# Slot-stage weight loads in other rooms and order, and products of zeros in TensorE's waits

## The chip, the core and the metric

One core of a Trainium2 chip runs the whole program. The metric is the device time of one execution in microseconds (us). The engines are PE (TensorE, the matrix engine; PEld are its weight loads), DVE (VectorE), ACT (ScalarE), POOL (GpSimd) and SP (SyncE, which only issues DMA transfers here). They run side by side and meet at semaphores. PE runs at one of two clocks, 1.2 or 2.4 GHz; the profile prints the granted clock as a share of the higher one, 0.50 or 1.00.

## The reference

Three layers follow one another on 14336 rows of 192 numbers (4 sequences of 3584). First a short convolution over 7 rows with 8 sets of weights. Then a mixture of experts over slots:

```python
logits = x @ phi                                  # 14336 x 32 slots, 4 of each of 8 experts
d = softmax over the rows (logits)
slot_input = (d.T @ x).reshape(8, 4, 192)
for e in range(8):
    h = np.maximum(slot_input[e] @ w1[e], 0.0)    # 4 x 1024
    slot_out[e] = h @ w2[e]                       # 4 x 192
x = (softmax over the slots (logits)) @ slot_out
```

Then a mixture of 8 experts of which each row takes two, those with the largest noisy logits:

```python
logits = x @ w_gate
noisy = logits + np.log1p(np.exp(x @ w_noise)) * noise
# the two largest of each row, softmax over the two, and for each expert e with its rows:
h = np.maximum(x[mask] @ w1[e], 0.0)
out[mask] += top2_w * (h @ w2[e])
```

All weights come as 32-bit numbers: per expert and layer a w1 of 192 x 1024 and a w2 of 1024 x 192, 768 KB each.

## The kernel before

The order of the work is written by hand: each engine has one list of instructions, and semaphores are waited for by name. Up to about 129 us the convolution and the slot logits run in 14 steps over the rows (`cv_ps` counts convolution products, `lg_ps` the logits' steps), while the second weights of the top-2 layer are scaled and split into halves (`w2_lo` counts the low halves, which DVE makes at L956; the room of the matrix is free then). Then comes the part that the change touches.

*The slot stage.* PE multiplies the slots' inputs with the first matrices of the 8 slot experts in four pairs (L1614, 8 products in 32-bit numbers for a pair, each done in two passes; `w1s_used` counts the experts done). ACT rectifies the sum (L789), PE turns it (L1621), DVE spreads it into `h_t` (L1070), and PE multiplies it with the second matrices of the 8 experts (L1633; `so_ps` counts the experts done). In between, `quads(q)` (L1597) turns the softmaxed slot weights of 16 x 128 rows, seven groups in all; ACT lays each group out (`c_rows_dense`, L775) and DVE copies it out (`turned_c`, L1061). DVE copies the result (L1090), PE turns it (L1638, `sot_ps`), DVE copies it in four places (L1094), PE multiplies it with the gate weights (L1645), and DVE spreads those into `gate_bd` (L1097).

*The loads.* Each matrix has a "room", a piece of on-chip memory that held something else: `stage1` is cut into r1 and r2, `x_ring` (the convolution's input) into x1 and x2, and so on; the profile names a room by its tile (`stage`, `x_ring`, `gate_room`, `cv_room`, `a_room`). SP issues the loads in a fixed order, each after a wait until its room is free: `load_w1` (L435) and `load_w2` (L438) for the slot experts, and at L518 the first matrices of the top-2 layer again, which PE multiplies with the slot outputs after the gate logits (`slot_matrices`, L1665). A wait at the head of SP's list holds back all issues behind it. First matrices have 96 partitions, second ones 128.

*From the gate logits to the lookups.* The gate logits (L1654) are seven groups of four products in 32-bit numbers, in two passes each, 128 x 64 wide, each with a weight load of its own. DVE copies five groups out (L1123), ACT two, and DVE and ACT make the noisy logits and the two largest of each row. ACT sums each pair's slot matrix (L811), DVE takes the largest (L1103), PE spreads it over the partitions (L1672). PE then counts classes (L1677) and works out each row's place in the lists of expert pairs (L1681 to L1731, in half precision up to L1692); ACT (L819, L820) and DVE (L1226, L1231, L1236) take part. The lookups (L1739) run in a loop of 14 groups. `tab_ps` tells DVE that the table is done; POOL then gathers the rows, ACT and DVE scale them, and PE begins the pair blocks: turning the gates (L1754), first products (L1764), second ones (L1785 and L1789). The blocks take the rest of the time, from 243 us on.

*Names.* `keep_clock` is new in the change; nothing in the kernel before runs products for their own sake.

Of the kernel before, what the change touches and what calls it, by code (L numbers as in the profile page):

```python
# [41 lines left out]
def soft_then_top2_moe(nc, x, weight, phi, s_w1, s_w2, w_gate, w_noise, noise, t_w1, t_w2, out, pay):  # L42
# [28 lines left out]
    QUADS_H = 3  # L71
# [6 lines left out]
    CR = 8  # L78
    T2_ORDER = (4, 5, 6, 7, 2, 3, 0, 1)
# [14 lines left out]
    with ExitStack() as ctx:  # L94
# [106 lines left out]
        cut = [3 * 4 * P]  # L201
        h_t = carve(FJ * E * (NS + SL)).rearrange("p (j x) -> p j x", j=FJ)
        so_rows = carve(D)
        cut = [4 * F]
        h_rows = carve(BANK)
# [49 lines left out]
        x1, x2 = ring[:, 4 * F:6 * F], ring[:, 2 * F:4 * F]  # L255
# [151 lines left out]
        def _(sp):  # L407
# [87 lines left out]
            load_w2(4)  # L495
            sp.wait_ge(w2_lo, 8)
            load_w2(3)
            sp.wait_ge(w1s_used, 4)
            load_w2(5)
            sp.wait_ge(w1s_used, 6)  # L500
            load_w2(6)
            load_w2(7)
            for e in range(E):
                if e == 0:
                    sp.wait_ge(w1s_used, E)
                elif e == 1:
                    sp.wait_ge(so_ps, 2)
                elif e == 2:
                    sp.wait_ge(so_ps, 4)
                elif e == 4:  # L510
                    sp.wait_ge(so_ps, 5)
                elif e == 5:
                    sp.wait_ge(so_ps, 6)
# [164 lines left out]
        def _(act):  # L678
# [106 lines left out]
            for q in range(2, 5):  # L785
                c_rows_dense(q)
# [4 lines left out]
            for q in range(5, QGROUPS):  # L791
# [90 lines left out]
        def _(dve):  # L882
# [179 lines left out]
            for q in range(QUADS_H):  # L1062
                turned_c(q)
# [10 lines left out]
            for q in range(QUADS_H, QGROUPS):  # L1074
# [374 lines left out]
        def _(pe):  # L1449
# [149 lines left out]
            for e in range(0, E, 2):  # L1599
                if e == E - 2:  # L1600
                    for q in range(QUADS_H):
                        quads(q)
                    pe.wait_ge(hilo_ready, 1)
                    for x in range(2):
# [273 lines left out]
```

## Time and profile before

| | us |
|---|---|
| median of 3 runs (lowest, highest) | 845.34 (844.66, 845.76) |
| profiled execution, its own time | 845.18 |
| span in the profile, first to last instruction | 843.3 |
| PE busy | 790.8 (94%) |
| DVE busy | 637.3 (76%) |
| ACT busy | 480.8 (57%) |
| mean granted clock | 0.953 |

The profile lists, for a stretch of time, how long each engine was busy, the clock granted to PE, the busy share of the 16 DMA engines and what they moved; in order of time, what each engine ran, with the idle time before it and what ended that; and for SP when each transfer was issued. A busy PE is not a PE at its peak: a matrix product at 1.2 GHz is as busy as one at 2.4. Idle time of an engine that nobody waits for costs nothing.

### The profile page before, as it was taken

To read this page: it belongs to the slowest core of one execution; us is meant where nothing else is said; L and a number is where in the kernel's file an instruction comes from. 1 tells how busy PE (TensorE), PEld (TensorE's weight loads), DVE (VectorE), ACT (ScalarE), POOL (GpSimd) and SP (SyncE) were. 2 spreads that over 40 slices of the span, in tenths; PEclk is the share of its full clock that TensorE was granted. 3 is DMA by queue.
4 is the path that set the end of the run, shared out by engine and by line. 5 is a ranking of instruction groups with operands and counts; after the bars stand their busy time and mean duration, and the time that the engine had idled before them with its cause. 6 is when DMAs were issued, how large, how long until landed. Compare 5 with 4: busy or idle time off the path is not lost. (4 is left out here: it accounts for less than half of the span.)

```text
span 843.3 us, 25471 instructions
## 1 busy us (share of the span) xinstructions
PE 790.8 (94%) x7467; PEld 583.1 (69%) x7468; DVE 637.3 (76%) x1628; ACT 480.8 (57%) x1060; POOL 354.7 (42%) x396
## 2 busy tenths in 40 slices
PE   4999987867969999999999999999999999999994
PEld 3555552734447888777777777777777777777773
DVE  6787776598958888877777777777777777777772
ACT  2566565133635555556666666666666666666662
POOL 7000001001033333345666666666666566666642
PEclk9999997765879999999999999999999999999998
DMA  9999969945022333334444445444444444444441
GB/s 246 271 293 327 336 187 257 279 120 160 11 72 80 88 98 84 92 106 116 108 114 108 112 108 117 109 110 111 112 107 114 116 108 112 107 116 105 118 110 19
DMA packets 98723, 115.21 MB, mean 137 GB/s; under 512 B 13088, under 2 KB 71824, under 8 KB 98544
## 3 DMA queue, kind: packets, MB, share of 16 engines
q1 hardware_dynamic: 80512, 97.59, 40.8%
q0 software_dynamic: 17536, 16.91, 12.1%
q8 instruction: 30, 0.49, 0.3%
q14 instruction: 21, 0.17, 0.1%
q10 hardware_dynamic: 624, 0.04, 0.0%
HBM read 39.74 MB, written 27.77 MB: 80 GB/s over the span
## 5 line engine op out<-in xcount | busy, mean ns | idle before, releaser
L1785 PE MATMUL ps<-w2hl,x_ring 128*128 x1848 | 339.3, 326 | 0.0
L841 ACT ACTIVATE x_ring<-ps 128x512 f16<-128x512 f32 x462 | 250.7, 595 | 107.8 <-PE ps L1764 104.9
L1386 DVE SCALAR_TENSOR_TENSOR x_ring<-ps,x_ring 128x512 f16<-128x512 f32 x462 | 297.2, 685 | 17.5 <-ACT x_ring L841 13.7
L637 POOL DMA_INDIRECT stage<-pay_rows,row_id x146 | 142.6, 976 | 247.1 <-PE ps L1764 189.5
L1785 PEld LDWEIGHTS ps<-w2hl,x_ring 128*128 128x128 f16 x1848 | 171.0, 98 | 90.9 <-issue 1.0
L651 POOL DMA_INDIRECT out_rows<-x_ring,row_out x146 | 182.5, 1250 | 58.3 <-issue 42.5
L1789 PE MATMUL ps<-w2hl,x_ring 128*128 x1848 | 190.6, 246 | 1.0 <-DVE x_ring L1386 1.0
L1789 PEld LDWEIGHTS ps<-w2hl,x_ring 128*128 128x128 f16 x1848 | 159.7, 98 | 31.5 <-DVE x_ring L1386 1.6
L1764 PE MATMUL ps<-c,x_ring 96*128 96x128 f16 x1848 | 142.4, 220 | 0.5 <-DVE c L1379 0.5
L847 ACT ACTIVATE x_ring<-ps,scl 128x192 f32<-128x192 f32 x146 | 61.4, 420 | 116.0 <-PE ps L1789 116.0
L1764 PEld LDWEIGHTS ps<-c,x_ring 96*128 96x128 f16 x1848 | 120.6, 98 | 0.9 <-issue 0.7
L1379 DVE COPY c<-ps 96x256 f16<-96x256 f16 (+1 forms) x146 | 37.9, 259 | 98.1 <-PE ps L1754 97.0
L1396 DVE SCALAR_TENSOR_TENSOR x_ring<-ps,scl,x_ring 128x192 f32<-128x192 f32 x146 | 60.4, 413 | 16.0 <-ACT x_ring L847 13.5
L858 ACT ACTIVATE stage<-stage 128x64 f16<-128x64 f32 x170 | 49.7, 347 | 8.6 <-DMA stage<-pay_rows,row_id 8.6
L621 POOL TENSOR_TENSOR cg<-cg,rst 128x256 f32<-128x256 f32 x14 | 10.1, 722 | 105.2 <-DVE rst L974 105.2
L1754 PE MATMUL ps<-ident,stage 128*96 128x128 f16 x231 | 37.3, 221 | 5.9 <-DVE stage L1404 5.9
L1459 PE MATMUL ps<-x_ring,cv_room 128*128 128x384 f32 x104 | 41.7, 499 | 0.0
L1404 DVE SCALAR_TENSOR_TENSOR stage<-stage 128x32 f16<-128x32 f32 x170 | 34.6, 244 | 3.8 <-ACT stage L858 3.8
L697 ACT ACTIVATE w2hl<-ps,w_st 128x384 f32<-128x384 f32 x28 | 14.7, 576 | 29.3 <-PE ps L1471 29.3
L1739 PE MATMUL ps<-stage 128*128 128x278 f16 x112 | 28.3, 431 | 2.7 <-ACT stage L829 2.7
L1485 PEld LDWEIGHTS ps<-ident,w2hl 128*96 128x96 f32 x224 | 23.8, 126 | 7.4 <-issue 6.5
L916 DVE TENSOR_SCALAR w2hl<-ps,w_st 128x384 f32<-128x384 f32 x28 | 16.6, 615 | 16.3 <-PE ps L1471 16.0
(352 smaller groups left out, 704.3 us busy)
## 6 DMA issues: line engine op xcount, KB each, us to landing
x_ring<-a_room SPq DMA_DIRECT2D x231, 192.0 KB
out_rows<-zero SPq DMA_DIRECT2D x14, 768.0 KB, 8.4
stage<-in_moe_w SPq DMA_DIRECT2D x13, 768.0 KB, 8.0
x_ring<-in_x SPq DMA_DIRECT2D x6, 1536.0 KB, 11.7
a_room<-in_moe_w SPq DMA_DIRECT2D x8, 768.0 KB, 9.3
x_ring<-in_moe_w SPq DMA_DIRECT2D x5, 768.0 KB, 12.7
stage<-pay_rows,row_id POOLq DMA_INDIRECT x146, 2.8
out_rows<-x_ring,row_out POOLq DMA_INDIRECT x146, 2.3
```

What stands on the lines that cost most here:

```text
L637: g.indirect_dma_start(crow[:, n % CR, :], None, pay[:, :], bass.IndirectOffsetOnAxis(ap=row_id[:, n:n + 1], axis=0)).then_inc(g_in[n % CR ...
L651: g.indirect_dma_start(out[:, :], bass.IndirectOffsetOnAxis(ap=row_out[:, n:n + 1], axis=0), y[:, n % 4, :], None, **added).then_inc(y_out ...
L841: a.activation(hh[:, m % 2, 4 * half:4 * half + 4, :].rearrange("p j q -> p (j q)"), ps[:, 2 + 2 * (m % 2) + half, :], ACT.Relu).then_inc( ...
L847: a.activation(y_lo[:, b % 2, :], ps[:, 6 + b % 2, D:2 * D], ACT.Copy, scale=sc(SC_UN)).then_inc(ylo_ready, 1)
L858: last = a.activation(csp[:, b % 4, k, 0:2, :], crow[:, b % CR, 0:NS].unsqueeze(1).to_broadcast([P, 2, NS]), ACT.Copy, scale=gate)
L1379: v.tensor_copy(c3[:, b % 2, 0:n, :].rearrange("p k q -> p (k q)"), ps[0:KS, 0, 0:n * P // 2].bitcast(F16)).then_inc(c3_ready, 1)
L1386: last = v.scalar_tensor_tensor(hl[:, m % 2, 4 * half:4 * half + 4, :].rearrange("p j q -> p (j q)"), ps[:, 2 + 2 * (m % 2) + half, :], 0. ...
L1396: v.scalar_tensor_tensor(y[:, b % 4, :], ps[:, 6 + b % 2, 0:D], sc(SC_UN), y_lo[:, b % 2, :], ALU.mult, ALU.add).then_inc(y_ready, 1)
L1459: t_.matmul(ps[:, cv_bank(r, g), 0:COLS], toep[:, h, :], x_ring[:, s % 2, :, h * GRP:(h + 1) * GRP], start=True, stop=False, skip_group_ch ...
L1764: mm = t_.matmul(ps[:, 2 + 2 * (m % 2) + j // 4, (j % 4) * P:(j % 4 + 1) * P], a3_blk[:, m % 4, j * P:(j + 1) * P], c3[:, b % 2, k, :], st ...
L1785: t_.matmul(ps[:, 6 + b % 2, 0:2 * D], hh[:, m % 2, j, :], w, start=k == 0 and j == 0, stop=False)
L1789: mm = t_.matmul(ps[:, 6 + b % 2, 0:D], hl[:, m % 2, j, :], w, start=False, stop=final and j == FJ - 1)
```

## The change

The loads get other rooms and another order. Expert 7's first matrix goes to x0, the head of `x_ring`, instead of r1, and is issued right after the convolution's last product. The second matrices of experts 4 to 7 move to r1, r2, x1 and gr2; PE multiplies the second matrices in the order 0, 1, 4, 5, 2, 6, 3, 7. `h_t`, `h_rows` and `so_rows` move to other places, and the first matrices of the top-2 layer go to other rooms and wait for other counts. Since x0 overlaps the places of the first turned groups, all of `quads` moves behind the last pair of first-layer products; DVE copies one group ahead of spreading `h_t` instead of three, and ACT lays groups 2 to 4 out after the rectification instead of ahead of it.

`keep_clock(n, bank)` runs n products of a 128 x 128 block of zeros with 384 columns of zeros, in half precision, into a bank that nobody reads. They stand ahead of the waits for DVE around L1638, L1645 and L1654 (3, 3 and 4), two after each group of gate logits, 10 and 14 around the product that spreads the largest sum, and 34 after the lookups.

```diff
-        w1_rooms = [r1, r2, x1, x2, gr2, cv1, gr1, r1]
-        w1_again_rooms = [r1, stage2[:, 0:2 * F], a3_f[:, 0:2 * F], a3_f[:, 2 * F:4 * F], r2, x1, cv1, x2]
+        w1_rooms = [r1, r2, x1, x2, gr2, cv1, gr1, x0]
+        w1_again_rooms = [cv1, stage2[:, 0:2 * F], r1, r2, a3_f[:, 0:2 * F], a3_f[:, 2 * F:4 * F], x1, x2]
...
-        w2_rooms = t2_rooms + [r2[:, 0:W2N], x1[:, 2 * F - W2N:2 * F], gr2[:, 0:W2N], cv1[:, 0:W2N]]
+        w2_rooms = t2_rooms + [r1[:, 0:W2N], r2[:, 0:W2N], x1[:, 2 * F - W2N:2 * F], gr2[:, 0:W2N]]
...
             load_w1(5)
+            load_w1(7)
+            sp.wait_ge(w2_lo, 5)
+            load_w2(0)
             sp.wait_ge(lg_ps, STEPS)
             load_w1(6)
-            for e in range(3):
-                sp.wait_ge(w2_lo, 5 + e)
-                load_w2(e)
+            sp.wait_ge(w2_lo, 6)
+            load_w2(1)
             sp.wait_ge(w1s_used, 2)
-            load_w1(7)
             load_w2(4)
...
             for e in range(E):
-                if e == 0:
-                    sp.wait_ge(w1s_used, E)
-                elif e == 1:
+                if e == 1:
                     sp.wait_ge(so_ps, 2)
...
             for e in range(0, E, 2):
-                if e == E - 2:
-                    for q in range(QUADS_H):
-                        quads(q)
...
+            def keep_clock(n, bank):
+
+                for _ in range(n):
+                    t_.matmul(ps[:, bank, 0:2 * D], zero16[:, 0:P], zero16[:, 0:2 * D], start=True, stop=True,
+                              skip_group_check=True)
+            keep_clock(3, 1)
             pe.wait_ge(sor_ready, 1)
...
+                keep_clock(2, 1)
             def slot_matrices(i):
...
+            keep_clock(10, 4)
             pe.wait_ge(part_max, E + 1)
...
+            keep_clock(14, 4)
             pe.wait_ge(gl_late, 2)
...
             pe.nop().then_inc(tab_ps, 1)
+            keep_clock(34, 1)
```

SP's queue from the end of the convolution to the first load of the top-2 layer; `96x2x1024` is a first matrix, `128x8x192` a second one. Before:

```order
L435 DMA cv_room<-in_moe_w 96x2x1024
L435 DMA gate_room<-in_moe_w 96x2x1024 [waits lg_ps]
L438 DMA stage<-in_moe_w 128x8x192 [waits w2_lo] x2
L438 DMA a_room<-in_moe_w 128x8x192 [waits w2_lo]
L435 DMA stage<-in_moe_w 96x2x1024 [waits w1s_used]
L438 DMA stage<-in_moe_w 128x8x192
L438 DMA a_room<-in_moe_w 128x8x192 [waits w2_lo]
L438 DMA x_ring<-in_moe_w 128x8x192 [waits w1s_used]
L438 DMA gate_room<-in_moe_w 128x8x192 [waits w1s_used]
L438 DMA cv_room<-in_moe_w 128x8x192
L518 DMA stage<-in_moe_w 96x2x1024 [waits w1s_used]
```

Now:

```order
L435 DMA cv_room<-in_moe_w 96x2x1024
L435 DMA x_ring<-in_moe_w 96x2x1024
L438 DMA stage<-in_moe_w 128x8x192 [waits w2_lo]
L435 DMA gate_room<-in_moe_w 96x2x1024 [waits lg_ps]
L438 DMA stage<-in_moe_w 128x8x192 [waits w2_lo]
L438 DMA stage<-in_moe_w 128x8x192 [waits w1s_used]
L438 DMA stage<-in_moe_w 128x8x192
L438 DMA a_room<-in_moe_w 128x8x192 [waits w2_lo]
L438 DMA x_ring<-in_moe_w 128x8x192 [waits w1s_used]
L438 DMA a_room<-in_moe_w 128x8x192 [waits w2_lo]
L438 DMA gate_room<-in_moe_w 128x8x192 [waits w1s_used]
L519 DMA cv_room<-in_moe_w 96x2x1024
```

The first matrix to `x_ring` (expert 7) stands ahead of the wait for the logits, where `stage` stood behind three second matrices; one second matrix moved ahead of `gate_room` (expert 6), and the first load of the top-2 layer has no wait left.

PE around the last pair of first-layer products, `slot_in` being the slots' inputs and `ident` the identity used to turn. Before, with line 1614 for the pair and 1633 for the second matrices:

```order
L1597 MATMUL ps<-ident,cv_room 128x128 x4
L1605 MATMUL ps<-ident,cls_m 28x28 x2
L1614 MATMUL ps<-gate_room,slot_in 32x512 x2
L1614 MATMUL ps<-stage,slot_in 32x512 x2
L1614 MATMUL ps<-gate_room,slot_in 32x512 x2
L1614 MATMUL ps<-stage,slot_in 32x512 x2
L1597 MATMUL ps<-ident,stage 128x128 x4
L1621 MATMUL ps<-ident,x_ring 128x128 x4
L1597 MATMUL ps<-ident,cv_room 128x128 x4
L1633 MATMUL ps<-stage,x_ring 32x192 x8
```

Now, where these lines are 1604 and 1628:

```order
L1604 MATMUL ps<-gate_room,slot_in 32x512 x2
L1604 MATMUL ps<-x_ring,slot_in 32x512 x2
L1595 MATMUL ps<-ident,cv_room 128x128 x4
L1611 MATMUL ps<-ident,stage 128x128 x4
L1595 MATMUL ps<-ident,stage 128x128 x4
L1616 MATMUL ps<-ident,cls_m 28x28 x2
L1628 MATMUL ps<-stage,x_ring 32x192 x8
L1595 MATMUL ps<-ident,cv_room 128x128 x4
L1628 MATMUL ps<-stage,x_ring 32x192 x8
L1595 MATMUL ps<-ident,stage 128x128 x4
```

No group is turned ahead of the last pair any more; one stands between it and the hidden rows, one behind them, and five between the experts.

PE from the last expert of the slot stage to the gate logits (`gate_bd`). Before:

```order
L1633 MATMUL ps<-cv_room,x_ring 32x192 x8
L1638 MATMUL ps<-sel,x_ring 96x32 x2
L1645 MATMUL ps<-gw,slot_out 128x16 x2
L1654 MATMUL ps<-gate_bd,x_ring 128x64 x12
L1654 MATMUL ps<-gate_bd,wins 128x64 x8
```

Now:

```order
L1628 MATMUL ps<-gate_room,x_ring 32x192 x8
L1634 MATMUL ps<-zero 128x384 x3
L1639 MATMUL ps<-sel,x_ring 96x32 x2
L1634 MATMUL ps<-zero 128x384 x3
L1647 MATMUL ps<-gw,slot_out 128x16 x2
L1634 MATMUL ps<-zero 128x384 x4
L1657 MATMUL ps<-gate_bd,x_ring 128x64 x4
L1634 MATMUL ps<-zero 128x384 x2
L1657 MATMUL ps<-gate_bd,x_ring 128x64 x4
```

Products of zeros stand ahead of each wait for DVE, and after every group of gate logits.

## Rows read from the trace of the kernel before

**Rows 1.** Stretches: us; busy (count) of PE, PEld, DVE, ACT, POOL; clock; DMA share; GB/s.
```profile
120.00:124.00 4.00, 2.78 (x41) 1.76 (x39) 3.77 (x8) 3.75 (x8) 0.62 (x1) 1.00 0.02 6
...
143.00:146.60 3.60, 3.57 (x16) 0.68 (x17) 0.00 (x0) 0.00 (x0) 0.00 (x0) 0.50 1.10 326
...
150.20:157.20 7.00, 6.71 (x132) 4.24 (x122) 4.63 (x14) 0.00 (x0) 0.00 (x0) 1.00 1.08 313
...
157.20:160.40 3.20, 1.18 (x9) 0.97 (x9) 1.65 (x9) 0.00 (x0) 0.00 (x0) 1.00 1.03 248
...
160.40:172.40 12.00, 12.00 (x56) 11.92 (x56) 6.14 (x13) 2.71 (x4) 0.00 (x0) 0.50 1.03 248
...
190.80:202.60 11.80, 11.80 (x83) 7.43 (x83) 9.57 (x27) 2.89 (x5) 2.06 (x6) 0.50 0.30 68
...
239.00:243.20 4.20, 0.02 (x1) 0.05 (x2) 0.41 (x2) 0.66 (x3) 3.10 (x3) 0.50 0.53 144
```

**Rows 2.** SP queue in order of time: start us, us, issue.
```profile
124.35 7.19 SPq L438 DMA_DIRECT2D stage<-in_moe_w  x2
...
134.57 0.39 SPq L438 DMA_DIRECT2D a_room<-in_moe_w  x1
```

**Rows 3.** PE in the slot stage: start us, us, instruction, count, [idle before, releaser].
```profile
135.90 0.60 PE L1614 MATMUL ps<-gate_room,slot_in 96*32 96x512 f32 x2
...
143.03 1.07 PE L1614 MATMUL ps<-gate_room,slot_in 96*32 96x512 f32 x2 [2.24 <-DMA stage<-in_moe_w]
...
149.35 1.31 PE L1633 MATMUL ps<-stage,x_ring 128*32 128x192 f32 x16
...
151.37 0.86 PE L1633 MATMUL ps<-stage,x_ring 128*32 128x192 f32 x16
...
152.74 1.51 PE L1633 MATMUL ps<-a_room,x_ring 128*32 128x192 f32 x32
...
156.29 0.48 PEld L1633 LDWEIGHTS ps<-cv_room,x_ring 128*32 128x32 f32 x16 [0.47 <-DMA cv_room<-in_moe_w]
...
160.36 5.32 PE L1654 MATMUL ps<-gate_bd,x_ring 128*128 128x64 f32 x24 [0.81 <-DVE gate_bd L1097]
...
180.60 0.62 PE L1665 MATMUL ps<-cv_room,slot_out 96*32 96x512 f32 x2 [0.30 <-DMA x_ring<-in_moe_w]
```

**Rows 4.** PE later, to the first pair block.
```profile
186.24 0.80 PE L1672 MATMUL ps<-ident,scl 128*128 128x128 f32 x2 [3.71 <-DVE scl L1103]
...
190.78 2.75 PE L1677 MATMUL ps<-ones,gate_room 128*112 128x1 f16 x28 [3.74 <-DVE gate_room L1190]
...
243.18 0.42 PE L1754 MATMUL ps<-ident,stage 128*96 128x128 f16 x2 [5.93 <-DVE stage L1404]
...
245.95 2.76 PE L1785 MATMUL ps<-w2hl,x_ring 128*128 x8
...
248.51 1.17 PE L1789 MATMUL ps<-w2hl,x_ring 128*128 x8
...
250.08 1.46 PE L1785 MATMUL ps<-w2hl,x_ring 128*128 x8
...
251.37 0.82 PE L1789 MATMUL ps<-w2hl,x_ring 128*128 x8
```

**Rows 5.** DVE from the gate logits on.
```profile
165.72 0.42 DVE L1123 COPY gate_room<-ps 128x256 f32<-128x256 f32 x1 [1.28 <-PE ps L1654]
...
169.20 0.42 DVE L1123 COPY gate_room<-ps 128x256 f32<-128x256 f32 x1 [0.49 <-PE ps L1654]
...
175.70 0.43 DVE L1141 TENSOR_SCALAR gate_room<-gate_room 128x512 f32<-128x512 f32 x1 [0.49 <-ACT gate_room L806]
...
186.03 0.16 DVE L1103 TENSOR_REDUCE scl<-l 128x1 f32<-128x4 f32 x1
...
203.32 0.25 DVE L1231 TENSOR_SCALAR halo<-col_iota,stage 28x85 f32<-28x85 f32 x1 [1.86 <-ACT stage L820]
```

**Rows 6.** ACT, the last slot sum.
```profile
182.58 0.60 ACT L811 ACTIVATE x_ring<-ps 128x512 f32<-128x512 f32 x1 [1.52 <-PE ps L1665]
```

More of the change, by code:

```diff
@@ L78, in soft_then_top2_moe @@
     CR = 8
+    W2_ORDER = (0, 1, 4, 5, 2, 6, 3, 7)
     T2_ORDER = (4, 5, 6, 7, 2, 3, 0, 1)
@@ L201, in soft_then_top2_moe @@
         cut = [3 * 4 * P]
+        so_rows = carve(D)
+        cut = [2 * F]
         h_t = carve(FJ * E * (NS + SL)).rearrange("p (j x) -> p j x", j=FJ)
-        so_rows = carve(D)
-        cut = [4 * F]
-        h_rows = carve(BANK)
+        h_rows = stage1[:, FJ * D:FJ * D + BANK]
         a_halves = cT_room.bitcast(F16).rearrange("p (i k f) -> p i k f", i=E // 2, k=2)
@@ L254, in soft_then_top2_moe @@
         r1, r2 = stage1[:, 0:2 * F], stage1[:, 2 * F:4 * F]
[L255 removed]
+        x0, x1, x2 = ring[:, 0:2 * F], ring[:, 4 * F:6 * F], ring[:, 2 * F:4 * F]
         gr1, gr2 = gate_room[:, 0:2 * F], gate_room[:, 2 * F:4 * F]
@@ L782, in _ @@
                          ).then_inc(h_zero, 1)
-            for q in range(2, 5):
-                c_rows_dense(q)
             act.wait_ge(w1s_used, E)
@@ L790, in _ @@
                              ps[:, 0, part * BANK // 2:(part + 1) * BANK // 2], ACT.Relu).then_inc(hr_ready, 1)
-            for q in range(5, QGROUPS):
+            for q in range(2, QGROUPS):
                 c_rows_dense(q)
@@ L1061, in turned_c @@
                 v.tensor_copy(cT(q), ps[:, 4 + q % 2, :]).then_inc(ctT_ready, 1)
-            for q in range(QUADS_H):
-                turned_c(q)
+            turned_c(0)
             dve.wait_ge(h_zero, 1)
@@ L1073, in _ @@
                 last.then_inc(ht_ready, 1)
-            for q in range(QUADS_H, QGROUPS):
+            for q in range(1, QGROUPS):
                 turned_c(q)
@@ L1599, in _ @@
             for e in range(0, E, 2):
-                if e == E - 2:
-                    for q in range(QUADS_H):
-                        quads(q)
-                    pe.wait_ge(hilo_ready, 1)
-                    for x in range(2):
-                        mm = t_.matmul(ps[0:NCL, 3, x * NCL:(x + 1) * NCL], cls_m[:, 4 + x, :], ident[0:NCL, 0:NCL],
-                                       start=True, stop=True)
-                    mm.then_inc(hilo_ps, 1)
                 for n in (e, e + 1):
@@ L1617, in _ @@
                 mm.then_inc(w1s_used, 2)
-            quads(QUADS_H)
+            quads(0)
             for j in range(FJ // 2):
@@ L1622, in _ @@
             mm.then_inc(ht_ps, 1)
-            quads(QUADS_H + 1)
-            for e in range(E):
-                if 0 < e <= QGROUPS - QUADS_H - 2:
-                    quads(QUADS_H + 1 + e)
+            quads(1)
+            pe.wait_ge(hilo_ready, 1)
+            for x in range(2):
+                mm = t_.matmul(ps[0:NCL, 3, x * NCL:(x + 1) * NCL], cls_m[:, 4 + x, :], ident[0:NCL, 0:NCL],
+                               start=True, stop=True)
+            mm.then_inc(hilo_ps, 1)
+            for n, e in enumerate(W2_ORDER):
+                if 0 < n <= QGROUPS - 2:
+                    quads(n + 1)
                 pe.wait_ge(w2_in[e], 48 if e < 4 else 16)
@@ L1629, in _ @@
                     j = FJ // 2 * (i % 2) + i // 2
-                    if e == 0:
+                    if n == 0:
                         pe.wait_ge(ht_ready, i + 1)
@@ L1633, in _ @@
                     mm = t_.matmul(ps[grp:grp + NS, 7, 0:D], h_t[:, j, e * NS:(e + 1) * NS], w2s(e)[:, j, :],
-                                   start=e == 0 and i < 4, stop=e == E - 1 and i >= FJ - 4, skip_group_check=True)
+                                   start=n == 0 and i < 4, stop=n == E - 1 and i >= FJ - 4, skip_group_check=True)
                 mm.then_inc(so_ps, 1)
+            def keep_clock(n, bank):
[3 more added lines that the diff above has]
+            keep_clock(3, 1)
             pe.wait_ge(sor_ready, 1)
@@ L1640, in _ @@
             mm.then_inc(sot_ps, 1)
+            keep_clock(3, 1)
             pe.wait_ge(so_ready, 4)
@@ L1647, in _ @@
             mm.then_inc(gbd_ps, 1)
+            keep_clock(4, 1)
             pe.wait_ge(gbd_ready, 1)
```

15 lines of the change are left out of this document (8 added, 7 removed).

## Prediction

> **What bounds the kernel now.** I read the busy and clock slices of the page first: between the end of the convolution and the first pair blocks TensorE (PE) is not full and its granted clock dips; after that PE is full, and the change does not touch it. Then I read the stretches one by one [rows 1], the SP queue [rows 2], PE's instructions in the slot stage [rows 3] and later [rows 4], and at last the DVE and ACT instructions that PE's results feed [rows 5, 6]. The reader is to see four things.
>
> First, the DMA engines are nearly idle from 120 to 124 us (busy share 0.02), but saturated from 143 on, and what is late there is named: PE waits 2.24 us for the last first-layer matrix (expert 7) at 143.03, waits again at 156.29 for the last second-layer matrix, and at 180.60 for the last of the matrices loaded for the top-2 layer [rows 1, 3]. Expert 7 was issued only after 134.57, in expert 0's room and behind three second matrices whose rooms came free late [rows 2]. Second, from 157.2 to 160.4 PE does 1.18 us of work in 3.2, the clock falls, and the gate logits then run 12.00 us, PE and its weight loads full, all at 0.50, that is 1.2 GHz [rows 1]; DVE waits for them at 165.72 and 169.20, ACT indirectly at 175.70 [rows 5]. Third, from 169 to 190 DVE is the bound; PE waits for it at 186.24 and 190.78, 3.7 us each [rows 4], and the 11.80 us of places and sums that follow are PE-full at 1.2 GHz; DVE waits 1.86 us for their result at 203.32 [rows 1, 5]. Fourth, PE waits 5.93 us before the first pair block [rows 4], is at 1.2 GHz from 239 on [rows 1], and runs that block's first products at half speed: eight in 2.56 us (245.95 to 248.51) against 1.29 us later (250.08 to 251.37) [rows 4].
>
> **Price of a product of zeros.** It is 128x128 by 128x384 in half precision, the shape of those eight. So one costs 0.161 us at 2.4 GHz and 0.32 us at 1.2 GHz. No row of before shows products of zeros holding the clock.
>
> **The loads and their order.** Expert 7's load goes to a room that is free when the convolution ends, so it runs in the idle gap before 124 us, and the fourth pair of first-layer products follows the third (which ends near 136.5, 135.90 plus 0.60 [rows 3]) without the wait: a pair takes 1.9 us at 2.4 GHz (180.60 to ACT's start at 182.58 [rows 3, 6]), so it ends near 138.4 instead of 146.6. Moved ahead of expert 6's load is one second-layer load, which costs that load 2.4 us; it is not needed before 136.5. The queue then has no hole: by the rates of [rows 1] (326 GB/s for second-layer matrices, 248 GB/s for 96-partition ones) 768 KB take 2.40 and 3.17 us. Before, from the issue at 134.57 [rows 2], six and nine of them were left, 6 x 2.40 + 9 x 3.17 = 42.9 us, and the last landed near 180.5: 3.0 us of latency and mixing on top. After, from the release at 131.1 (the second issue of the 124.35 row leaves the queue at 131.5 [rows 2]) seven and eight are left, 16.8 + 25.4 = 42.2 us: the last second-layer matrix lands between 150.2 and 152 (2.2 to 4 us on top), the very last one near 131.1 + 42.2 + 3.0 = 176.3, so 4.2 us earlier.
>
> PE in between: rectifying, turning and spreading the hidden rows took 2.7 us, from 146.6 to the first second-layer product at 149.35 [rows 3], so the first comes near 141. Five steps of a transposition group plus one expert at 1.37 us (151.37 to 152.74 [rows 3]) and three experts at about 0.75 (half of the 1.51 at 152.74) give 150 to 151. That is about when the last matrix lands, so neither hides much of the other. I take the end of the stage at 151.8 instead of 157.15, **5.3 us earlier** (bounds 4.3 and 6.3). DVE's ten small class operations now stand right ahead of its copy of the stage's result; they end about when the last matrix lands, and what they could add is inside these bounds.
>
> **Products in the three short waits.** Three, three and four of them are 0.48, 0.48 and 0.64 us at 2.4 GHz. PE's idle time there is 3.2 - 1.18 = 2.0 us, so 1.6 us fit: cost nothing. At 1.2 GHz they take 3.2 us and push the chain back by 1.1.
>
> **Gate logits.** One group is 8 weight loads and products, 11.92 / 56 = 0.213 us each at 1.2 GHz [rows 1], 1.71 us. No row shows this line at 2.4 GHz; if it halves, as the 128x384 product does, a group is 0.85 us and with two products of zeros 1.17. The third group then ends 3.19 us after the start instead of 5.12: 1.9 us. Of DVE's waits of 0.49 at 169.20 and 0.49 at 175.70 [rows 5] I count 0.3 and 0.5 as gone. So DVE's chain gains 2.7 us, and would reach the reduction of the largest slot sums (186.03 [rows 5]) at 186.03 - 5.3 - 2.7 = 178.0.
>
> **What is late next: the queue.** That reduction also needs the last top-2 matrix: landing 176.3, then from product to ACT's sum 180.60 to 182.58 plus 0.60 [rows 3, 6], 2.6 us, or 1.9 more at 1.2 GHz. PE waits for single matrices from about 166 on with gaps of 4 us, so its clock has probably fallen: 178.9 to 180.8. The ten products of zeros stand behind that pair; at 1.2 GHz they are 3.2 us, beside ACT's sum and DVE's next steps of about 3, so they cost at most 0.3. I take 180.5, **5.5 us earlier** than 186.03 (bounds 4.5 and 8). So most of the gate logits' gain is lost to the queue.
>
> **Places and sums.** Ten and fourteen products keep PE full from 176 to about 186, so the clock should be up when this part starts. Its gain is bounded by DVE's wait of 1.86 and by about 0.3 of an earlier sum; nothing if the clock falls again. I take **1.5** (0 to 2.1). If the fourteen run at 1.2 GHz, they take 4.5 us where PE waited 3.74 [rows 4]: 0.8 lost.
>
> **The last wait.** The clock is up at the end of the lookups; 34 products take 34 x 0.161 = 5.5 us of a wait of 5.93 [rows 4], so they end about 0.4 us before the first block can start. At 2.4 GHz the first eight products save 1.3 us and those around them some more, but ACT's and DVE's steps between them do not scale: **2.0** (0 to 3). Later blocks are the same as before.
>
> **Sum.** 5.5 + 1.5 + 2.0 = 9.0 us. The profiled execution took 845.18 us (span 843.3), 0.16 below the median of the runs, so 836.2.
>
> **Rivals.** *The queue does not bind.* If the last load lands before 175.3, DVE's chain ends last: 8.0 + 2.1 + 2.0 = 12.1, 833.1 us. Against it: 1.0 us less than the sum of loads gives.
>
> *The clock is lost before the gate logits.* PE's work in 157.2 to 160.4 is thin and the load of the last matrix can leave another hole ahead of it. Then the short products cost 1.1, and each group of logits 1.71 + 0.64 us: after six groups 3.8 us more at 175.70. The reduction comes at 186.03 - 5.3 + 1.1 + 3.8 = 185.6, only 0.4 earlier; with the last wait's 2.0 and nothing else, and some delay in the places, 843 us.
>
> *Products of zeros do not hold the clock (the slower side).* Then the previous case holds, the fourteen cost 0.8, and the last wait turns: the 1.7 us until the clock falls at 239 [rows 1] take 10 products, the other 24 take 7.7 us, so PE is ready at 246.7 instead of 243.18, 3.5 late, with no gain after. -0.4 + 0.8 + 3.5 = 3.9 slower, 849 us. It decides when more than about 3 of the 34 run at 1.2 GHz. For it: PE was full in 160.4 to 172.4 and the clock stayed down [rows 1], so not all work counts. Against it: 384 columns of full width are the work of the blocks, in which the clock is up by 250.08 [rows 4].
> The Trainium skill, page "TensorE: Matmul & The Clock Gate", Part 1 (The HAM clock gate), makes the gate a matter of how busy PE has been, and lets the data matter only for a peak-current limit that one busy core does not trip. By that rule this rival would have next to no chance and the rest would gain it; no run shown here has such products in number.
>
> *The loads are not earlier.* If the early issues only wait in the queue, the stage ends as before, and 2.7 + 1.5 + 2.0 remain: 839. Against it: the share of 0.02 in 120 to 124.
>
> **How the numbers follow.** Forecast 0.55 (833.5 to 839), queue not binding 0.12, clock lost 0.20 (841 to 844.5), zeros do not hold it 0.07, loads not earlier 0.06. 0.2% of 845.3 is 1.7 us, about what a measurement can tell: faster is below 843.6. That is 0.55 + 0.12 + 0.06 and 0.12 of the clock case, 0.85; same 0.08; slower 0.07. The range 832 to 842.5 leaves out the slower side and most of the clock case.
>
> **What would show it.** The fourth pair follows the third with no DMA wait; the DMA share is near 1 in 120 to 124 and without hole from 133; the second-layer products end near 152; the gate logits take about 8.2 us at 1.00; DVE waits for ACT's sum just ahead of the reduction, near 180; DVE's wait of 1.86 is gone; PE starts the first block where it did relative to the lookups' end, and its eight products take 1.3 us. Gate logits at 0.50, or zeros still running when the first gates are ready, would make the prediction wrong; so would a DVE that never waits for the queue.

## The result, and the profile after

The changed kernel takes 840.17 us (median of 5 runs, 837.93 to 844.30) against 844.66 (843.80 to 845.76) for the kernel before, run beside it: a ratio of 0.9949, 95% interval 0.9932 to 0.9967. It is 4.5 us faster, inside the predicted range, and half of the 9.0 us forecast. Its profiled execution is the longest of the five, 844.30 us (span 842.4), only 0.9 below the profiled execution of before, and it shows much of what went missing. (In a later group one execution of an experiment, 1166.55 us, and one of the kernel before, 1601.15 us, were disturbed and are left out.)

SP's queue in the changed kernel, in order of time (start us, us, issue):

```profile
124.88 0.73 SPq L435 DMA_DIRECT2D gate_room<-in_moe_w  x1
131.76 2.70 SPq L438 DMA_DIRECT2D stage<-in_moe_w  x3
...
143.87 2.85 SPq L519 DMA_DIRECT2D cv_room<-in_moe_w  x1
```

PE in the slot stage and later (start us, us, instruction, count, [idle before, releaser]):

```profile
138.23 0.60 PE L1604 MATMUL ps<-x_ring,slot_in 96*32 96x512 f32 x2
...
140.64 1.48 PE L1628 MATMUL ps<-stage,x_ring 128*32 128x192 f32 x16
...
149.80 0.86 PE L1628 MATMUL ps<-a_room,x_ring 128*32 128x192 f32 x16 [0.82 <-DMA a_room<-in_moe_w]
153.44 0.86 PE L1628 MATMUL ps<-gate_room,x_ring 128*32 128x192 f32 x16 [2.78 <-DMA gate_room<-in_moe_w]
...
157.27 1.44 PE L1634 MATMUL ps<-zero 128*128 128x384 f16 x4
158.50 1.81 PE L1657 MATMUL ps<-gate_bd,x_ring 128*128 128x64 f32 x8
160.10 0.85 PE L1634 MATMUL ps<-zero 128*128 128x384 f16 x2
160.74 1.81 PE L1657 MATMUL ps<-gate_bd,x_ring 128*128 128x64 f32 x8
...
192.00 2.52 PE L1683 MATMUL ps<-ones,gate_room 128*112 128x1 f16 x28 [1.77 <-DVE gate_room L1188]
...
238.44 5.68 PE L1634 MATMUL ps<-zero 128*128 128x384 f16 x34
244.21 0.28 PE L1761 MATMUL ps<-ident,stage 128*96 128x128 f16 x2
...
246.65 1.47 PE L1792 MATMUL ps<-w2hl,x_ring 128*128 x8
247.96 0.82 PE L1796 MATMUL ps<-w2hl,x_ring 128*128 x8
```

Stretches (us; busy and count of PE, PEld, DVE, ACT, POOL; granted clock; DMA share; GB/s):

```profile
119.00:124.00 5.00, 3.77 (x48) 3.17 (x52) 3.98 (x9) 4.41 (x11) 0.62 (x1) 1.00 0.69 170
131.60:133.00 1.40, 1.40 (x12) 0.43 (x8) 1.30 (x6) 1.40 (x3) 0.41 (x1) 0.50 0.06 13
140.00:149.00 9.00, 8.98 (x125) 5.58 (x123) 5.68 (x24) 2.68 (x5) 0.00 (x0) 1.00 1.10 329
158.40:173.80 15.40, 15.40 (x70) 14.28 (x70) 7.26 (x16) 2.73 (x5) 0.00 (x0) 0.50 1.04 235
238.00:244.00 6.00, 5.85 (x36) 3.25 (x34) 1.72 (x10) 0.59 (x2) 3.09 (x3) 1.00 0.50 137
```

DVE's waits for the gate logits, for ACT, and in the places:

```profile
160.35 0.42 DVE L1121 COPY gate_room<-ps 128x256 f32<-128x256 f32 x1 [2.16 <-PE ps L1657]
...
176.94 0.43 DVE L1139 TENSOR_SCALAR gate_room<-gate_room 128x512 f32<-128x512 f32 x1 [1.55 <-ACT gate_room L805]
...
204.32 0.25 DVE L1229 TENSOR_SCALAR halo<-col_iota,stage 28x85 f32<-28x85 f32 x1 [1.85 <-ACT stage L819]
```

The reader is to see this. The fourth pair of first-layer products ends near 138.8, without the 2.24 us wait of [rows 3]; the DMA engines are busy for 0.69 of the stretch from 119 to 124 (0.60 of the part from 120 to 124, where [rows 1] had 0.02). The last wait is used: 34 products of zeros end with the arrival of the first gates, the clock is 1.00 throughout, and the first block's eight products take about 1.3 us (246.65 to 247.96) where [rows 4] had 2.56. But PE waits 2.78 us for the last second-layer matrix, the clock falls right after that wait, and the gate logits run 15.40 us at 0.50, longer than the 12.00 of [rows 1], since the zeros between them are slow too. The slot stage's lead is lost there, and DVE still waits 1.85 us in the places, as in [rows 5].

### The profile page after: what moved, and what is told of

It is laid out like the page before. It is cut to its first block and busy times, and to the rows that moved or that the text cites. A ratio compares the mean times of both kernels' runs of the same rounds, so it can differ in the third digit from the quotient of the medians.

```text
span 842.4 us, 25635 instructions
## 1 busy us (share of the span) xinstructions
PE 802.1 (95%) x7549; PEld 589.3 (70%) x7550; DVE 637.7 (76%) x1628; ACT 481.1 (57%) x1060; POOL 355.1 (42%) x396
## 5 line engine op out<-in xcount | busy, mean ns | idle before, releaser
L915 DVE TENSOR_SCALAR w2hl<-ps,w_st 128x384 f32<-128x384 f32 x28 | 16.6, 615 | 16.9 <-PE ps L1469 16.6
```

## Experiments

Twelve runs, in three groups, each with the kernel before beside it. The first table has the times; the second takes the profiled execution of each apart. Its columns are the landing of the last second-layer matrix (in brackets the time between the first and the last of the landings that its 16 DMA engines report), the landing of the last load of the top-2 layer, the start of DVE's reduction of the slot sums, the time from PE's first count to the first lookup, and the time from the first turned gates to the end of the span. All are us.

| kernel | median (lowest to highest), runs | before beside it | ratio, 95% interval |
|---|---|---|---|
| again | 840.12 (838.03 to 846.03), 12 | 844.95 | 0.9967 (0.9944 to 0.9989) |
| loads_only | 843.54 (841.65 to 846.17), 10 | 844.95 | 0.9987 (0.9974 to 0.9999) |
| zeros_only | 841.57 (840.05 to 844.23), 7 | 844.95 | 0.9970 (0.9955 to 0.9985) |
| fill_wait | 838.30 (836.88 to 842.86), 6 | 844.95 | 0.9931 (0.9910 to 0.9952) |
| hold_again | 839.03 (838.18 to 841.41), 6 | 845.29 | 0.9940 (0.9919 to 0.9961) |
| short_again | 837.44 (834.86 to 840.35), 6 | 845.29 | 0.9911 (0.9890 to 0.9931) |
| no_group | 839.54 (839.18 to 840.51), 6 | 845.29 | 0.9944 (0.9926 to 0.9963) |
| no_mid | 839.27 (838.43 to 841.47), 6 | 845.29 | 0.9949 (0.9929 to 0.9969) |
| fill_slot | 838.94 (838.04 to 842.65), 6 | 845.31 | 0.9922 (0.9906 to 0.9937) |
| hold_slot | 837.71 (836.53 to 840.61), 6 | 845.31 | 0.9911 (0.9893 to 0.9930) |
| last_only | 843.34 (841.51 to 844.70), 12 | 845.31 | 0.9978 (0.9966 to 0.9990) |
| fill_twice | 838.78 (836.75 to 840.26), 6 | 845.31 | 0.9918 (0.9901 to 0.9935) |

| profiled execution | its time | last second-layer matrix | last top-2 load | reduction | counts to lookups | gates to end |
|---|---|---|---|---|---|---|
| before | 845.18 | 156.25 (2.33) | 180.47 | 186.03 | 18.17 | 600.1 |
| after | 844.30 | 153.39 (3.01) | 179.11 | 187.26 | 17.95 | 598.2 |
| again | 838.58 | 154.19 (3.82) | 178.85 | 183.47 | 16.18 | 598.1 |
| loads_only | 843.86 | 153.01 (3.51) | 177.31 | 184.24 | 18.18 | 600.7 |
| zeros_only | 841.57 | 156.26 (2.57) | 180.88 | 185.50 | 17.26 | 597.9 |
| fill_wait | 840.59 | 154.79 (4.88) | 180.79 | 185.41 | 16.21 | 598.1 |
| hold_again | 838.52 | 152.41 (2.05) | 178.45 | 183.07 | 16.19 | 598.1 |
| short_again | 840.35 | 153.62 (3.14) | 177.46 | 183.26 | 17.94 | 598.3 |
| no_group | 839.63 | 154.24 (4.34) | 179.76 | 184.39 | 16.19 | 598.1 |
| no_mid | 838.43 | 152.95 (3.60) | 178.23 | 182.86 | 16.58 | 598.1 |
| fill_slot | 842.65 | 157.94 (6.82) | 180.06 | 185.07 | 17.86 | 598.3 |
| hold_slot | 839.35 | 152.23 (1.85) | 178.87 | 183.50 | 16.19 | 598.3 |
| last_only | 843.01 | 156.52 (2.39) | 181.06 | 185.78 | 18.17 | 598.1 |
| fill_twice | 839.12 | 154.59 (5.00) | 179.35 | 183.97 | 16.20 | 598.0 |

The last three columns make up the time: in `again` 2.56 + 1.99 + 1.96 us are gained, 6.5 of the 6.60 between 845.18 and 838.58; in `after` -1.23 + 0.22 + 1.91 give 0.90 of 0.88.

### again: the changed kernel once more

> The changed kernel once more, unchanged, for a second profile: its five runs spread from 837.9 to 844.3 us, and the one profile of it, at 844.3, shows the clock at 0.50 over all gate logits after a wait of 2.78 us for the last second-layer matrix. Theory (the clock decides): runs between 837 and 845 again; if this profile's run is near 838 to 840, its gate logits run at 1.00, a group in about 1.2 us instead of 2.24, and the reduction of the slot sums (187.3 in the slow profile) comes near 182, set by the queue's last load. Rival (something else spreads the runs, the transfers for example): a run near 838 with the gate logits at 0.50 as well, and the gain elsewhere.

No edit. Its twelve runs fall in two groups with nothing between: seven from 838.03 to 841.12, five from 844.46 to 846.03. With the five runs of the result, eleven of seventeen lie at 837.93 to 841.59 and six at 844.30 to 846.03. The mean granted clock that each run lists goes with it: 0.972 to 0.979 in the eleven, 0.959 to 0.967 in the six. The profile of `again` is one of the eleven: PE at the last second-layer matrix, and the stretch of the gate logits.

```profile
154.23 1.08 PE L1628 MATMUL ps<-gate_room,x_ring 128*32 128x192 f32 x16 [3.14 <-DMA gate_room<-in_moe_w]
155.24 1.14 PE L1634 MATMUL ps<-zero 128*128 128x384 f16 x3
...
158.32 0.81 PE L1634 MATMUL ps<-zero 128*128 128x384 f16 x4
159.29 1.10 PE L1657 MATMUL ps<-gate_bd,x_ring 128*128 128x64 f32 x8 [0.15 <-DVE gate_bd L1095]
```
```profile
154.20:158.20 4.00, 3.97 (x29) 2.40 (x30) 0.97 (x5) 0.00 (x0) 0.00 (x0) 0.57 1.03 233
...
159.20:167.40 8.20, 8.11 (x70) 7.63 (x70) 4.73 (x11) 2.71 (x4) 0.00 (x0) 1.00 1.04 239
```

PE waits as long here, 3.14 us, and the clock falls here too (0.57 from 154.2 to 158.2). The difference is that it is up again before the gate logits begin: the last four zeros take 0.81 us at 158.32 instead of 1.44 at 157.27, and the logits 8.20 us instead of 15.40. That all seventeen runs part by whether the ten zeros bring the clock back in time rests on these two profiles, on the mean clock of each run and on `fill_wait` below; what decides it in one execution is open.

### loads_only and zeros_only: one half of the change each

`loads_only` is the changed kernel without any product of zeros, as the diff shows; `zeros_only` is the kernel before with these seven lines, at the same places.

```diff
-            keep_clock(3, 1)
...
-            keep_clock(3, 1)
...
-            keep_clock(4, 1)
...
-                keep_clock(2, 1)
...
-            keep_clock(10, 4)
...
-            keep_clock(14, 4)
...
-            keep_clock(34, 1)
```

> The changed kernel with every product of zeros taken out (loads, rooms and order as changed). Theory (each part gives its own share): the stage ends 2.9 to 3.5 us earlier, gate logits at 1.2 GHz cost 1.71 us a group instead of 2.24, the first blocks run at 1.2 GHz as before: 841 to 842.5 us, with a spread of about 2 us as the kernel before. Rival 1 (the products of zeros are in the way more than they help): 839 or less, faster than the changed kernel's median. Rival 2 (the loads give nothing by themselves): 844 to 845.

> The kernel before with the products of zeros at the same seven places, loads and rooms as before. Theory: the second-layer products run straight up to the three short waits there (157.2 to 160.4, clock 1.00), so the products hold the clock in most runs; gate logits at 1.00, the reduction bound by the last load (180.5 plus 2.6), first blocks at 1.00: 2.6 + 2.0 and up to 2 for places and sums, 838.5 to 840.5 us. Rival (the products do not hold the clock over the short waits): gate logits 0.64 us a group longer, 3.8 us lost, 2.0 won at the blocks: 845 to 847.

```profile
153.05 1.50 PE L1628 MATMUL ps<-gate_room,x_ring 128*32 128x192 f32 x16 [2.63 <-DMA gate_room<-in_moe_w]
```
```profile
241.20:247.00 5.80, 5.25 (x31) 3.68 (x32) 3.61 (x10) 3.80 (x10) 3.78 (x4) 0.50 0.34 81
```

These are PE at the last second-layer matrix and the stretch of the first block in `loads_only`; the next is the stretch of the gate logits in `zeros_only`.

```profile
160.30:168.60 8.30, 8.23 (x70) 7.63 (x70) 4.80 (x12) 2.83 (x5) 0.00 (x0) 1.00 1.04 242
```

And PE at the last second-layer matrix in `zeros_only`:

```profile
156.30 0.86 PE L1633 MATMUL ps<-cv_room,x_ring 128*32 128x192 f32 x16 [1.11 <-DMA cv_room<-in_moe_w]
```

By the medians the loads alone are worth 1.4 us, which is barely clear of the noise (the interval ends at 0.9999), and the zeros alone 3.4; both are less than was expected of them. Together they make 4.8, as much as the median of `again`; but that median lies between the 6.3 us of the lower group (its median is 838.66) and the next to nothing of the upper one, so it does not show that the two halves add up. What the new rooms and the new order of the loads give apart was not tried. With the loads alone the reduction starts 1.8 us earlier than before, and nothing follows: places at 18.18, the first block at 1.2 GHz. With the zeros alone the logits take 8.30 us at 1.00 instead of 12.00 at 0.50; the reduction gains only 0.5, because the queue is as late as before (180.88). PE's wait for the last matrix is 1.11 us there, and the clock holds.

### fill_wait and fill_twice: zeros in the waits for the last second-layer matrices

```diff
+                if n >= E - 2:
+                    keep_clock((3, 14)[n - E + 2], 1)
```

Three and fourteen more products of zeros stand ahead of PE's waits for the last two matrices; `fill_twice` is the same kernel in a later group.

> The changed kernel with 3 and 14 more products of zeros ahead of PE's waits for the last two second-layer matrices, the wait of 0.8 and 2.8 us in which PE stood still before the clock fell. Theory (that hole loses the clock): the clock stays at 1.00 from there through the gate logits in nearly all runs, the runs lie closer together, and the time is that of the changed kernel's faster runs, 836 to 838.5 us. Rival (the clock falls for another reason, or the short products alone decide it): spread and median as the changed kernel's, 840.

> This is fill_wait unchanged, for the comparison with fill_slot and hold_slot on one chip and for the spread of its runs. If PE's wait for the last second-layer matrix is what loses the clock in part of the runs of the changed kernel, none of these runs is above 843: median 837.5 to 839. If it is chance, about half of them lie at 844 to 846.

```profile
151.32 2.45 PE L1622 MATMUL ps<-zero 128*128 128x384 f16 x14
154.84 0.86 PE L1635 MATMUL ps<-gate_room,x_ring 128*32 128x192 f32 x16 [1.07 <-DMA gate_room<-in_moe_w]
155.63 0.66 PE L1622 MATMUL ps<-zero 128*128 128x384 f16 x3
```

PE's idle time ahead of the last matrix is 1.07 us, and the clock does not fall. None of the twelve runs of the two is above 842.86, nor is any of the thirty of the five kernels below that keep these zeros and compute everything. So the waits for the last two second-layer matrices, of which the last is the longer, are what makes the upper group possible, and filling them takes that group away.

### hold_again: the reloads wait until the last second-layer matrix has landed

```diff
+            sp.wait_ge(w2_in[W2_ORDER[-1]], 16 if W2_ORDER[-1] >= 4 else 48)
             for e in range(E):
```

> This is fill_wait with one more wait at the head of SP's list: the first load of the top-2 layer is issued only after the last second-layer matrix of the slot stage has landed. Theory (the last second-layer matrix is late because its pieces share the DMA engines with the eight loads behind it, so that its last piece lands about 3 us after its first): that matrix lands 1 to 2 us earlier than the 154.8 us of fill_wait, the second-layer products end at 153.7 to 154.7 instead of 155.7, and the gate logits start as much earlier; the DMA engines then stand still for about 2 us, so the last load of the top-2 layer lands 0 to 1.5 us later than the 180.8 of fill_wait. The time: if the last load of the top-2 layer decides, 838.3 to 840; if the slot stage's end decides, 837 to 838. Rival (the spread of the landings belongs to the engines themselves and not to the loads behind): the last matrix lands where it did, the top-2 loads about 2 us later, and the time is 839.5 to 841.

```profile
149.00:152.30 3.30, 2.60 (x31) 1.33 (x28) 2.15 (x10) 0.00 (x0) 0.00 (x0) 1.00 0.44 130
152.40:154.40 2.00, 2.00 (x25) 1.02 (x23) 0.00 (x0) 0.00 (x0) 0.00 (x0) 1.00 0.38 90
```

The matrix lands at 152.41, and at 152.23 in `hold_slot` below, which has the same wait; in the nine profiles with the new order and without this wait it lands at 152.95 to 157.94 (154.79 in `fill_wait`). The last load of the queue is no later, 178.45, though the DMA engines' share (the column before the last) was only about 0.4 from 149.0 to 154.4. The landings show what goes with it. A load is split over 16 DMA engines, and the trace has a landing for each; the times between the first and the last of them, load after load, are, in us:

```
after       0.73 0.73 0.71 0.73 1.23 1.74 3.01 | 3.15 3.21 3.38 3.45 3.45 3.48 3.40 2.03
fill_slot   0.66 3.74 3.70 4.60 4.17 4.79 6.82 | 6.25 5.95 5.84 5.81 5.82 5.80 4.89 3.79
hold_again  0.60 0.68 0.68 0.68 1.29 2.27 2.05 | 0.78 0.74 0.75 0.75 0.73 1.86 1.88 1.20
```

(Seven second-layer matrices, then eight loads of the top-2 layer.) Some of the 16 landings fall behind the rest. In `fill_slot` it is a single one, by 2.8 us within one load, where the other fifteen of that load land within 0.90; at the last second-layer matrix of `fill_wait` six of them come 3.5 to 4.9 us after the first. The lag stays while loads are queued, and is gone after the gap in `hold_again`. The Trainium skill, page "DMA: Bandwidth & Descriptors", section "Queues, rings and completion order", gives an issuing engine's queue one ring on each of the 16 DMA engines, and says that each engine takes what is in its ring in order. These traces agree as far as they go: a landing that is late stays late by about as much on the loads behind it. The trace does not name the engine of a landing, so that it is the same engine each time is argued and not shown, and why one falls behind is open. Open too is why the last load is no later for the gap. The first five loads of the top-2 layer land 2.9 us apart here and 3.3 us apart in `again`, but 3.0 to 3.1 us apart in `fill_slot`, where the lag is 6 us, so the lag by itself does not set that distance.

The time, 839.03, is not below that of `fill_wait`: the fourteen zeros run until 153.5, after the matrix is there, and the stage ends only 1.35 us earlier (154.34 against 155.69).

### short_again: one load less in the queue

```diff
-                sp.dma_start(w1_again(e), t_w1_v[e]).then_inc(w1_in[e], 16)
+                f_in = F if e < 6 else F // 2
+                sp.dma_start(w1_again(e)[:, :, 0:f_in], t_w1_v[e][:, :, 0:f_in]).then_inc(w1_in[e], 16)
```

> This is fill_wait with the top-2 layer's first matrices of experts 6 and 7 loaded by half only (512 of their 1024 columns); the other half of both is left out, so what is computed from it is not the reference's. It takes one matrix, about 3.3 us of the DMA engines, out of the queue ahead of the reduction of the largest slot sums. Theory (the queue's last load sets the reduction): the last load lands near 177.5 instead of 180.8, and DVE's reduction comes 1 to 3 us earlier than the 185.4 of fill_wait, until DVE's own chain of noisy logits ends last; the time is 836 to 837.3, by 1 to 2.3 us below fill_wait's 838.3. Rival (DVE's chain or ACT ends last anyway): the load lands earlier and the reduction stays within 0.4 us, time 838 to 838.6.

The second half of the columns of experts 6 and 7 is left out. The last load lands at 177.46, and the reduction starts at 183.26, 2.1 us earlier than in `fill_wait` and 0.7 earlier than in `fill_twice`. The median, 837.44, is 1.3 us below the 838.78 of the twelve runs of `fill_wait` and `fill_twice`; the ranges overlap. Together with DVE's rows it says that the queue is what ends last:

```profile
183.26 0.16 DVE L1102 TENSOR_REDUCE scl<-l 128x1 f32<-128x4 f32 x1 [2.54 <-ACT x_ring L811]
```

DVE still waits 2.54 us for ACT's sum here, as it waits 1.2 to 3.5 us in `again`, `fill_wait` and `hold_again`: even a load less does not make DVE's own chain the last. The profile, the longest of the six runs, loses in the places what it won here: 17.94 us from the counts to the lookups. PE waits 1.37 us for DVE ahead of the counts, in spite of the fourteen zeros, and the clock falls at 189.0, 1.0 us after they begin.

```profile
188.01 2.14 PE L1686 MATMUL ps<-ones,gate_room 128*112 128x1 f16 x24 [1.37 <-DVE gate_room L1189]
```

### no_group and no_mid: two of the places without zeros

`no_group` takes the two behind each group of gate logits out of `fill_wait`, `no_mid` the ten and fourteen around the product that spreads the largest slot sum:

```diff
-                keep_clock(2, 1)
```
```diff
-            keep_clock(10, 4)
             pe.wait_ge(part_max, E + 1)
...
-            keep_clock(14, 4)
```

> This is fill_wait without the two products of zeros that stand behind each group of gate logits. Theory (the gate logits' own products, 128x64 and full width, keep the clock at 2.4 GHz once it is up): a group takes 0.85 us instead of 1.15, the third group is ready 0.9 us earlier, but DVE is the bound soon after; the time is 837.5 to 838.3. Rival (they don't keep it, as the kernel before ran 12 us of them at 1.2 GHz with PE full): the clock is at 0.50 for the gate logits, a group takes 1.7 us, the noisy logits come 2 to 3 us later, and the time is 840 to 842.

> This is fill_wait without the ten and fourteen products of zeros around the product that spreads the largest slot sum. Theory (they hold the clock over PE's two waits there, and that is what lets the places and sums run faster): without them PE runs the counts and places at 1.2 GHz, the stretch from the counts to the lookups takes 18.2 us as in the kernel before instead of 16.2, and the time is 1.5 to 2.2 us above fill_wait's 838.3, at 839.8 to 840.5. Rival (the profile of fill_wait shows the clock at 0.50 from 191.8 to 195.2 and from 198.6 on even with them, so they hold too little to matter): within 0.5 us of fill_wait.

```profile
158.30:165.50 7.20, 6.71 (x60) 6.51 (x64) 4.18 (x10) 2.60 (x5) 0.00 (x0) 1.00 1.04 230
```
```profile
187.60 2.74 PE L1683 MATMUL ps<-ones,gate_room 128*112 128x1 f16 x28 [3.73 <-DVE gate_room L1188]
```

The first line is the stretch of the gate logits in `no_group`, the second PE at the counts in `no_mid`. In `no_group` the clock stays at 1.00 without the zeros between the groups, and the seven groups take 7.1 us instead of 8.1; the median is not below those with the zeros. In `no_mid` the clock is at 0.50 until 193.9, yet the stretch from the counts to the lookups takes 16.58 us and not the 18.2 that the theory expected, near the 16.2 of `fill_wait`: it is up from 193.9 to 197.3. The median is 0.5 us above 838.78, within the spread. Neither group of zeros can be shown to earn its place once the stage's end is filled.

### fill_slot and hold_slot: zeros in the waits for the top-2 loads too

```diff
             for i in range(E // 2):
+                keep_clock((0, 0, 16, 6)[i], 4)
                 slot_matrices(i)
```

`hold_slot` adds the wait of `hold_again`.

> This is fill_wait with 16 and 6 more products of zeros ahead of PE's waits for the third and the fourth pair of the top-2 layer's first matrices. In all profiles so far the clock falls in those waits, the last pair then takes 3.64 us at 1.2 GHz where 1.92 is seen at 2.4, and DVE waits 1.2 to 3.5 us for the sum that follows. Theory (the queue's last load and the last pair behind it set DVE's reduction, and the clock is worth 1.7 us of it): the last pair takes 1.9 to 2.3 us, the reduction comes 2.6 to 3.2 us after the last load's landing instead of 4.6, the clock is up when the counts start, and the time is 836 to 837.3. Rival (DVE's chain is within 1 us of being last, or the clock falls later in the places anyway): 837.5 to 838.5.

> This is fill_slot with the wait of hold_again: the first load of the top-2 layer is issued only when the last second-layer matrix has landed. Theory (the spread of that matrix's pieces comes from the loads behind it, and costs the slot stage's end 1 to 2 us; the last load of the queue is not later for it): the last second-layer matrix lands near 152.4, the last load near 178.5, and the time is 0 to 1.5 us below that of fill_slot. Rival (the hole of 2 us in the queue is paid at its end): 0.5 to 2 us above fill_slot.

```profile
180.20 1.92 PE L1671 MATMUL ps<-x_ring,slot_out 96*32 96x512 f32 x16 [0.53 <-DMA x_ring<-in_moe_w]
...
185.07 0.16 DVE L1101 TENSOR_REDUCE scl<-l 128x1 f32<-128x4 f32 x1
```
```profile
173.73 2.27 PE L1672 MATMUL ps<-a_room,slot_out 96*32 96x512 f32 x16 [1.70 <-DMA a_room<-in_moe_w]
...
179.01 3.64 PE L1672 MATMUL ps<-x_ring,slot_out 96*32 96x512 f32 x16 [0.97 <-DMA x_ring<-in_moe_w]
```

The first two lines are of `fill_slot`, the others of `hold_slot`. In the profile of `fill_slot` the last pair takes 1.92 us at 2.4 GHz, and DVE no longer waits. But the last piece of the last second-layer matrix landed 6.82 us after its first (157.94), so the gate logits came late, and DVE's chain ended last. The clock fell at 191.0, behind a wait of 1.77 us ahead of the counts, and the places took 17.86 us. The median, 838.94, is that of `fill_wait`; in the profile of `hold_slot` the clock fell at 175.2, behind a wait of 1.70 us, in spite of the zeros, and its last pair took 3.64. `hold_slot` has the lowest median of all complete kernels, 837.71; against the 838.78 of the runs without these two edits that is not settled.

### last_only: the 34 zeros behind the lookups by themselves

```diff
+            keep_clock(34, 1)
```

> This is the kernel before with nothing but the 34 products of zeros behind the lookups. Theory (they hold the clock over PE's wait for the first gates, as the prediction's last term says): the lookups end as before, the first second-layer products of the first block take 1.3 to 1.5 us instead of 2.6, the blocks' part is 2.0 to 2.6 us shorter, and the time is 842.4 to 843. Rival (the gain in the profiles of the other kernels came from an earlier and fuller stretch before, and the zeros push the first block back): 844.5 to 845.5.

```profile
237.16 5.68 PE L1639 MATMUL ps<-zero 128*128 128x384 f16 x34
243.01 0.28 PE L1760 MATMUL ps<-ident,stage 128*96 128x128 f16 x2 [0.16 <-DVE stage L1404]
...
245.36 1.47 PE L1791 MATMUL ps<-w2hl,x_ring 128*128 x8
```

2.0 us by the medians, and the stretch from the first gates to the end is 598.1 instead of 600.1; all before it is as in the kernel before (18.17 in the places). The zeros end 0.16 us before the gates come.

## Why the prediction was right, and where its size was not

**The last wait: right.** 2.0 us forecast; 1.8 to 2.2 in every profile with the 34 zeros, and 2.0 in `last_only` alone. The rival that zeros don't hold the clock fell with it. The Trainium skill, page "TensorE: Matmul & The Clock Gate", Part 1 (The HAM clock gate), lets PE's busy-ness and not its data decide; the 1.00 from 238 to 244 agrees. The 15.40 us with PE full at 0.50 in the changed kernel do not agree: there a busy PE stayed at 1.2 GHz.

**Gate logits: right where the clock held.** 1.17 us for a group was forecast, and seven of them take 8.1 us in `again`, `zeros_only` and `fill_wait`, 1.16 each. In the other case 2.35 was forecast, and 2.24 is seen (158.50 to 160.74 and so on).

**Places and sums: the size right in `again`, the reason only in part.** 1.5 us was forecast (0 to 2.1), and 1.99 is seen in `again`, where DVE's wait at L1229 is gone:

```profile
198.42 0.24 DVE L1229 TENSOR_SCALAR halo<-col_iota,stage 28x85 f32<-28x85 f32 x1
```

The prediction gave the gain to the ten and fourteen zeros. Of the ten profiles with them six take 16.2 us from the counts to the lookups, one 17.3 and three 17.9; of the four without them three take 18.2 and one, `no_mid`, 16.6. So the zeros go with the gain, but it can come without them and can fail to come with them: in `short_again` and `fill_slot` the clock, at 1.00 over the gate logits, falls 1.0 and 1.2 us after the counts begin, behind waits of 1.4 and 1.8 us. The places are a second stretch in which the clock is left to chance; what settles it there was not found.

**The queue: the mis-sized term.** The text took the last second-layer matrix at 150.2 to 152 and the very last load at 176.3; they land at 153.4 and 179.1 in `after`, 154.2 and 178.9 in `again`. Its sum was 131.1 + 16.8 for the matrix and 2.2 to 4 us on top; 5.5 and 6.3 came on top. Two things are in that. SP's issue behind the wait for DVE came at 131.76, and the DMA engines moved next to nothing until 133.0 (share 0.06), 1.9 us after the 131.1 that the sum started from. And the last pieces of the last matrix come 3.0 to 3.8 us after its first: the first landed at 150.4 in both profiles, inside the forecast, but the sum went by the mean rate of all sixteen engines, and PE waits for the slowest. (The kernel before had 2.33 us between them already.) So the stage ended 1.8 to 2.9 us earlier (155.31 and 154.29 against 157.15) and not 5.3. The reduction follows from the same term: 4.6 us after the last landing in `again` (178.85 to 183.47) against the 4.2 forecast, so it is 2.6 us earlier and not 5.5. That the queue and not DVE's chain ends last was right for `again`, so the rival in which the queue does not bind fell; where the clock is lost, as in `after`, DVE's chain is last. The rival in which the loads are not earlier fell too, as the last second-layer matrix lands 1.5 to 4.0 us before the 156.25 of the kernel before in all kernels with the new order but one (`fill_slot`).

**The clock lost before the gate logits: the rival that came in part of the runs.** It had a chance of 0.20 and came in 6 of 17. Its cause was named in the prediction ("the load of the last matrix can leave another hole ahead of it"), its time was too low: 843 forecast, 844.3 to 846.0 seen, as the reduction came 1.2 us later than before instead of 0.4 earlier. It probably follows from the mis-sized term: with the matrix at 150 to 152 PE, done with the matrix before it at 150.7, would have waited 1.3 us at most, and `zeros_only` kept its clock behind 1.11; no run shows that case itself.

The two together are the whole miss: 6.6 us instead of 9.0 where the clock comes back (the queue's term 2.9 lower, the places 0.5 higher), next to nothing where it does not, and 4.5 to 4.8 in the medians. That the median fell into the range is in part luck. It holds while fewer than half of the runs lose the clock, one of five in the result and five of twelve in `again`; with more than half it would have been above 844, outside the range.

## What to carry to other kernels

A sum of loads at the mean rate came out near the landing of a matrix's first pieces here; what waits for a matrix waits for the slowest of sixteen engines, so add the spread that the trace shows for loads late in a full queue. Where a change counts on PE's clock, look at the wait ahead of the step that it speeds up: one of about 3 us left the clock to chance here, and products of zeros in that wait settled it, though only for that step and not for the places behind it. Look at several runs before trusting one profile, because the same kernel can have two times.

## What the runs showed of the hardware that was not expected

One landing of sixteen fell behind by 2.8 us within one load (`fill_slot`), and the lag grew to 6.82 and stayed at 5.8 to 6.3 over six more loads while the queue was full. A gap in the queue brought it from 2.05 to 0.78 us (`hold_again`), and the last load was no later for it. The eight loads of the top-2 layer, all of 768 KB, landed 2.9 to 3.0 us apart for the first five in `hold_again` and `hold_slot`, 3.0 to 3.1 in `fill_slot`, 3.4 to 3.6 in `after` and 3.5 in `fill_wait`; why is open. Products of 128x64 with a weight load each kept the clock at 1.00 for 7.1 us in `no_group`, and did not bring it back in 12.00 us in the kernel before [rows 1].
